# Delta-rule attention inside a fused kernel: 128-token chunks of two batches against 64-token chunks of four batches

### Which function is being tuned?

```python
batch, n_heads, seq, head_dim = (4, 8, 768, 48)

def _attn_ref(q, k, v, beta):
    B, H, S, D = q.shape
    k_n = k / (np.linalg.norm(k, axis=-1, keepdims=True) + 1e-06)
    state = np.zeros((B, H, D, D), dtype=np.float32)
    y = np.zeros_like(q)
    for t in range(S):
        kt, vt, bt = (k_n[:, :, t], v[:, :, t], beta[:, :, t, None])
        y[:, :, t] = np.einsum('bhd,bhde->bhe', q[:, :, t], state)
        v_old = np.einsum('bhde,bhd->bhe', state, kt)
        state = state + bt[:, :, :, None] * np.einsum('bhd,bhe->bhde', kt, vt - v_old)
    return y

def reference(**kwargs):
    attn_out = _attn_ref(**attn_kwargs)
    x = attn_out.transpose(0, 2, 1, 3).reshape(B * S, H * D)   # 3072 x 384
    x = _moe_ref(x=x, **moe_kwargs)              # s * relu(x @ w_in)**2 + b, then @ w_out
    return _moe2_ref(x=x, **moe2_kwargs)         # top-1 routing over 8 experts
```

### What does the change do?

A chunk now has 64 tokens, and a job is one chunk of all four batches: two batches are stacked on the 128 partitions (tokens 0 to 63 from one, 64 to 127 from the other, `ab`), and there are still two units of 8 heads and 12 jobs. Each job now needs the state of the job just before it. The 128x128 matrices of a unit are block-diagonal with two 64x64 blocks, so the refinement has 4 corrections and 3 gathers. The key products are made per 64x64 quadrant into two banks, and the quadrants that stay zero are cleared once. The products with the state, the output products and the state's change are split by `ab`. The small and the large blocks of both units lie in one bank and are one chain with one eviction for each step, in turn on VectorE and ScalarE. The lists `phase` of all engines have a new order; of them TensorE's is shown, without the lines removed.

```diff
     C = 128
-    NC = S // C
-    N = B * H
+    W = 64
+    AB = C // W
+    JOBS = S // W
+    NC = JOBS // 2
+    HG = B // AB
+    U = HG * H
+    N = 2 * U
     DP = 64
     HP = H // 2
     SB, LB = 8, 32
     SMALL_STEPS = SB - 1
     LARGE_STEPS = LB // SB - 1
     BLOCK_STEPS = 2 * LARGE_STEPS + 1
-    REFINE = C // LB + 2
+    REFINE = W // LB + 2
     DELTAS = REFINE - 1
-    HG = 2
+    SMALL_ON_DVE = tuple(range(0, SMALL_STEPS, 2))
+    SMALL_ON_ACT = tuple(range(1, SMALL_STEPS, 2))
 
     with ExitStack() as ctx:
         sb = lambda n, s, t: ctx.enter_context(nc.sbuf_tensor(n, s, t))
@@ -34,32 +40,31 @@
         large_blk = sb("a_large_blk", [C, C], F32)
...
         sumsq = sb("a_sumsq", [C, N], F32)
         norm = sb("a_norm", [C, N], F32)
         normp = sb("a_normp", [C, N], F32)
         rnorm = sb("a_rnorm", [C, N], F32)
         kn = sb("a_kn", [C, N, DP], F32)
-        kx = sb("a_kx", [C, HG * H, DP], F32)
+        kx = sb("a_kx", [C, U, DP], F32)
         vb = sb("a_vb", [C, N, D], F32)
-        ksq = sb("a_ksq", [C, HG * H, D], F32)
-        resid_b = sb("a_resid_b", [C, N, D], BF16)
-        delta = sb("a_delta", [C, DELTAS, N, D], BF16)
...
 
         b_rows = sb("a_b_rows", [C, N // 2, C], F32)
         kT = sb("a_kT", [C, N // 2, C], F32)
@@ -76,20 +81,20 @@
...
+        y_T = sb("a_y_T", [C, HP, 2 * HG, C], F32)
         prep_bank = [ctx.enter_context(nc.psum_tensor(f"a_prep{n}", [C, 512], F32)) for n in range(4)]
         solve_bank = [ctx.enter_context(nc.psum_tensor(f"a_solve{n}", [C, 512], F32)) for n in range(4)]
 
-        once = "made made_v beta_in beta_t".split()
+        once = "made made_v cleared beta_in beta_t".split()
         by_half = "k_in q_in v_in b_in y_stored0 y_stored1".split()
-        by_job = dict(squared=1, b_copied=1, norm_step=3, rooted=1, vb=1, trans_mm=4, trans_out=4, small_dve=SMALL_STEPS,
-                      small_act=SMALL_STEPS)
-        by_group = dict(kx=1, kn=1, kb=1, prod_mm=2, mask_out=4, p_out=4, l_hi=1, l_lo=1, l_small=1, l_offT=1, l_diag=1,
-                        p_ready=1, off_mm=1, off_out=1, small_mm=SMALL_STEPS, small_x=1, block_mm=BLOCK_STEPS,
-                        large_out=LARGE_STEPS + 1, w_out=LARGE_STEPS, large_x=1, sum_mm=REFINE, rb=REFINE, d_mm=REFINE,
+        by_job = dict(squared=1, norm_step=3, rooted=1, vb=1, trans_mm=4, trans_out=4, small_mm=SMALL_STEPS,
+                      small_dve=len(SMALL_ON_DVE), small_act=len(SMALL_ON_ACT), block_mm=BLOCK_STEPS,
+                      large_out=LARGE_STEPS + 1, w_out=LARGE_STEPS)
+        by_group = dict(kx=1, kn=1, kb=1, prod_mm=1, mask_out=4, p_out=4, l_hi=1, l_lo=1, l_small=1, l_offT=1, l_diag=1,
+                        p_ready=1, off_mm=1, off_out=1, small_x=1, large_x=1, sum_mm=REFINE, rb=REFINE, d_mm=REFINE,
                         d_out=REFINE, kv_mm=1, state=1, y_mm=1, y_out=1)
-        jobs_before = dict(norm_step=1, vb=2, kb=2, trans_mm=1, l_lo=1, off_out=1, large_out=1, rb=2, kv_mm=2, state=2, y_out=1)
+        jobs_before = dict(norm_step=1, vb=2, kb=2, trans_mm=1, mask_out=1, p_out=1, l_lo=1, off_out=1, large_out=1, rb=2, kv_mm=2, state=1, y_mm=2, y_out=1)
         s = {n: sem("a_" + n) for n in once}
         sh = [{n: sem(f"a_{n}_{hf}") for n in by_half} for hf in range(2)]
...
-        def products(n, r):
-
-            return prep_bank[2 + r if n == 0 else r]
-
-        def product(n, r, t):
-            return products(n, r)[:, :].rearrange("c (p t n) -> c p t n", p=2, t=2)[:, :, t, :]
-
-        trans_bank = lambda n: prep_bank[(2, 3, 0, 1)[n]]
-        off_bank = lambda i: heads(prep_bank[2 + i][:, :].bitcast(F16), C)
-        sum_bank = lambda i: solve_bank[i][:, :].rearrange("c (p r d) -> c p r d", r=2, d=DP)
+        solve_pair_bank, turn_bank = prep_bank[0], prep_bank[1]
+
+        def product(r, t):
+            return prep_bank[2 + r][:, :].rearrange("c (p t n) -> c p t n", t=2, n=W)[:, :, t, :]
+
+        off_bank = heads(turn_bank[:, :].bitcast(F16), C)
+        small_got = heads(solve_pair_bank[:, 0:U * SB], SB)
+        large_got = heads(solve_pair_bank[:, 0:U * LB], LB)
+        sum_bank = lambda i: heads(solve_bank[i][:, :], DP)
         d_bank = lambda i: solve_bank[HG + i]
         y_bank = lambda i: heads(solve_bank[i][:, :], C)
...
             def load_k(hf, c):
-                for b in range(HG * hf, HG * hf + HG):
-                    sp.dma_start(k_raw[:, gs(b), :], k[b, :, bass.ds(c * C, C), :].rearrange("h p d -> p h d")
-                                 ).then_inc(sh[hf]["k_in"], 16)
+                for ab in range(AB):
+                    sp.dma_start(k_raw[rows(ab), hs(hf), :], k[batches(ab), :, bass.ds(token(hf, c), W), :]
+                                 .rearrange("b h t d -> t (b h) d")).then_inc(sh[hf]["k_in"], 16)
 
...
+            def load_b(hf, c):
+                for ab in range(AB):
                     for r in range(2):
-                        sp.dma_start(paired(q_raw, b)[:, r, :, :], q[b, r * HP:(r + 1) * HP, bass.ds(c * C, C), :]
-                                     .rearrange("h p d -> p h d")).then_inc(sh[hf]["q_in"], 16)
-
-            def load_b(hf, c):
-                for b in range(HG * hf, HG * hf + HG):
-                    for r in range(2):
-                        sp.dma_start(b_rows[DP * r:DP * r + DP, gp2(b), :],
-                                     beta[b, r * HP:(r + 1) * HP, bass.ds(c * C, C)].unsqueeze(0)
-                                     .to_broadcast([DP, HP, C])).then_inc(sh[hf]["b_in"], 16)
+                        sp.dma_start(b_rows[DP * r:DP * r + DP, hf * HG * HP:(hf + 1) * HG * HP, rows(ab)],
+                                     beta[batches(ab), :, bass.ds(token(hf, c), W)].rearrange("b (p r) t -> r (b p) t", r=2)[r]
+                                     .unsqueeze(0).to_broadcast([DP, HG * HP, W])).then_inc(sh[hf]["b_in"], 16)
 
...
-            def scores(job, i, n, r):
-                if job:
-                    hf, c = job
-                    act.wait_ge(sg["prod_mm"][i], count("prod_mm", job, n + 1))
-                    if r == 0:
-                        act.wait_ge(sg["mask_out"][i], count("mask_out", job, 2 * n + 1))
-                    nc.scalar.activation(two(p_T[:, gs(HG * hf + i), :])[:, r, 2 * n:2 * n + 2, :], product(n, r, 1), ACT.Copy
+                                         heads(turn_bank[:, :], C), ACT.Copy).then_inc(sj["trans_out"], 1)
+
+            def scores(job, i, q):
+                if job:
+                    hf, c = job
+                    r, ab = 1 - q // 2, q % 2
+                    act.wait_ge(sg["prod_mm"][i], count("prod_mm", job, 1))
+                    if q == 0:
+                        act.wait_ge(sg["y_mm"][i], count("y_mm", job, 1, 2))
+                    if q >= 2:
+                        act.wait_ge(sg["mask_out"][i], count("mask_out", job, q - 1))
+                    nc.scalar.activation(own(p_T[:, gs(HG * hf + i), :], r, ab), product(r, 1)[rows(ab)], ACT.Copy
                                          ).then_inc(sg["p_out"][i], 1)
 
...
             def small_out(job, n):
                 if job:
                     hf, c = job
-                    act.wait_ge(sg["small_mm"][0], count("small_mm", job, n + 1))
-                    nc.scalar.activation(t_small[:, gs(HG * hf), :], heads(prep_bank[0][:, 0:H * SB], SB), ACT.Copy
-                                         ).then_inc(sj["small_act"], 1)
+                    act.wait_ge(sj["small_mm"], count("small_mm", job, n + 1))
+                    nc.scalar.activation(t_small[:, hs(hf), :], small_got, ACT.Copy).then_inc(sj["small_act"], 1)
 
...
-            def large_out(job, i, n):
-                if job:
-                    hf, c = job
-                    act.wait_ge(sg["block_mm"][i], count("block_mm", job, 2 * n + 1))
-                    nc.scalar.activation(t_large[:, gs(HG * hf + i), :], heads(prep_bank[i][:, 0:H * LB], LB), ACT.Copy
-                                         ).then_inc(sg["large_out"][i], 1)
+                    nc.scalar.activation(l_off[:, gs(HG * hf + i), :], off_bank, ACT.Copy).then_inc(sg["off_out"][i], 1)
+
+            def large_out(job, n):
+                if job:
+                    hf, c = job
+                    act.wait_ge(sj["block_mm"], count("block_mm", job, 2 * n + 1))
+                    nc.scalar.activation(t_large[:, hs(hf), :], large_got, ACT.Copy).then_inc(sj["large_out"], 1)
...
             def update_out(job, i):
                 if job:
                     hf, c = job
                     act.wait_ge(sg["d_mm"][i], count("d_mm", job, REFINE))
-                    nc.scalar.activation(u[:, gs(HG * hf + i), 0:D], heads(d_bank(i)[:, 0:H * D], D), ACT.Copy
-                                         ).then_inc(sg["d_out"][i], 1)
+                    for ab in range(AB):
+                        last = nc.scalar.activation(u[rows(ab), us(i), ab, 0:D], heads(d_bank(i)[rows(ab), 0:H * D], D), ACT.Copy)
```

(243 more changed lines are left out.)

349 lines of the change are left out of this document (134 added, 215 removed).

### What does the profiler show before the change?

One profiled execution on the slowest core, in us unless ns is written; L12 is line 12 of the kernel. 1 busy time (PEld: TensorE's weight loads), 2 busy tenths in 40 slices (PEclk: granted clock), 3 DMA queues, 4 the chain that ended last, 5 costly groups with the idle time before them and its releaser, 6 DMA issues.

```text
span 1043.7 us, 26542 instructions
## 1 busy us (share of the span) xinstructions
PE 989.5 (95%) x10935; PEld 856.9 (82%) x10935; DVE 564.2 (54%) x1077; ACT 482.0 (46%) x988; POOL 323.9 (31%) x292
## 2 busy tenths in 40 slices
PE   4799999999999857999999999999999999999998
PEld 3699999989999846887887878878788798988988
DVE  3677777776776626544343443443446456556524
ACT  2566667666666425433343333433435345433322
POOL 4665565556566410011020020200201822212212
PEclk9899999999999988999999999999999999999995
DMA  7323322333320016110010010100106251355121
GB/s 150 68 61 84 78 62 67 71 84 83 84 69 18 19 49 213 58 54 8 0 61 0 0 60 0 60 0 0 61 1 214 88 177 54 134 181 182 60 101 38
DMA packets 132346, 74.40 MB, mean 71 GB/s; under 512 B 78696, under 2 KB 123760, under 8 KB 132240
## 3 DMA queue, kind: packets, MB, share of 16 engines
q1 hardware_dynamic: 129840, 68.16, 23.4%
q10 hardware_dynamic: 2400, 4.72, 1.2%
HBM read 58.50 MB, written 14.35 MB: 70 GB/s over the span
## 4 chain that ended last, share of the span: by engine, by line
PE 56%; ACT 2%; DVE 2%; DMA 1%; issue 1%; SPq 0%; ACTq 0%; DVEq 0%
PE m_out L1611 29%; PE m_hid L1611 25%; DMA m_raw<-in_moe_w_in_dram 1%; DVE m_act_r L1482 1%; ACT m_x_f L1256 1%; PE m_out L1633 1%; PE m_out L1643 0%; DVE m_g_lo L1485 0%; ACT m_g_hi L1239 0%; DVE m_early_weights L1350 0%; ACT m_act_r L1236 0%; ACT m_early_weights L1213 0%; ACTq L1258 0%; ACT m_early_weights L1275 0%; SPq L1061 0%
## 5 line engine op out<-in xcount | busy, mean ns | idle before, releaser
L1482 DVE SCALAR_TENSOR_TENSOR m_act_r<-m_act_r,m_sb_col 128x512 f32<-128x512 f32 x96 | 81.1, 844 | 136.4 <-ACT m_act_r L1236 136.1
L1185 POOL TENSOR_TENSOR m_early_weights<-m_raw,m_early_weights 128x384 fp32r<-128x384 f32 x56 | 61.1, 1095 | 210.6 <-ACT m_early_weights L1272 210.0
L1171 POOL TENSOR_TENSOR m_sq<-m_x_f 128x512 f32<-128x512 f32 x18 | 20.1, 1132 | 324.5 <-ACT m_x_f L1256 323.7
L1236 ACT ACTIVATE m_act_r<-m_hid 128x512 f32<-128x512 f32 x96 | 57.2, 596 | 133.4 <-PE m_hid L1611 133.4
L1239 ACT ACTIVATE m_g_hi<-m_act_r,m_sb_col 128x512 fp32r<-128x512 f32 x96 | 69.7, 726 | 103.5 <-DVE m_act_r L1482 103.5
L1485 DVE SCALAR_TENSOR_TENSOR m_g_lo<-m_act_r,m_sb_col,m_g_hi 128x512 fp32r<-128x512 f32 x96 | 72.2, 752 | 76.3 <-ACT m_g_hi L1239 76.3
L1611 PE MATMUL m_hid<-m_ex_hi,m_early_weights 128*128 128x512 f32 (+1 forms) x336 | 109.4, 389 | 3.1 <-DVE m_ex_lo L1498 3.1
L1611 PE MATMUL m_hid<-m_x_hi,m_early_weights 128*128 128x512 f32 x288 | 97.2, 399 | 15.5 <-DVE m_x_lo L1356 15.5
L583 DVE TENSOR_TENSOR a_resid_b<-a_vb,a_solve 128x384 bf16<-128x384 f32 x144 | 78.3, 552 | 53.7 <-PE a_solve L810 32.2
L1611 PE MATMUL m_out<-m_early_weights,m_g_hi 128*128 128x384 f32 x400 | 106.9, 349 | 0.0
L1611 PE MATMUL m_out<-m_g_hi,m_early_weights 128*128 128x512 f32 x288 | 97.3, 392 | 1.4 <-DVE m_g_lo L1485 1.4
(11 more groups left out here) (222 smaller groups left out, 2384.4 us busy)
## 6 DMA issues: line engine op xcount, KB each, us to landing
m_raw<-in_moe_w_dram SPq DMA_DIRECT2D x56, 384.0 KB, 6.8
a_b_rows<-in_beta_dram SPq DMA_DIRECT2D x48, 128.0 KB, 3.2
a_k_raw<-in_k_dram SPq DMA_DIRECT2D x24, 192.0 KB, 3.2
a_q_raw<-in_q_dram SPq DMA_DIRECT2D x48, 96.0 KB, 2.8
a_v_raw<-in_v_dram SPq DMA_DIRECT2D x24, 192.0 KB, 3.8
xT_scratch<-a_y_T SPq DMA_DIRECT2D x48, 96.0 KB, 2.1
m_x_raw<-xT_scratch SPq DMA_DIRECT2D x6, 768.0 KB, 4.4
x2T_scratch<-m_x_f ACTq DMA_DIRECT2D x6, 768.0 KB, 3.5
```

Source lines behind the costliest of these rows:

```text
L1171: nc.gpsimd.tensor_tensor(sq[:, min(k, 1), :], x2_f[:, k, :], x2_f[:, k, :], ALU.mult).then_inc(s["x2_sq"], 1)
L1185: nc.gpsimd.tensor_tensor(w1_part(1, f), w1_raw[:, :, c], f32(w1_part(0, f)), ALU.subtract).then_inc(e["w1_lo_ready"], 1)
L1236: nc.scalar.activation(act_r[:, f % RING, :], hid[f % RING][:, :], ACT.Relu).then_inc(s["relu_ready"], 1)
L1482: nc.vector.scalar_tensor_tensor(out=rr, in0=rr, scalar=sb_col[:, 0:1], in1=rr, op0=ALU.mult, op1=ALU.mult).then_inc(s["sq_ready"], 1)
```

### How long did it take before?

| | before |
|---|---|
| median of 3 runs | 1048.07 us (1045.75 to 1049.2) |
| the profiled execution: its own time | 1046.12 us |
| the profiled execution: span of the trace | 1043.7 us |
| granted TensorE clock, mean over the span | 0.976 |
| PE busy over the span | 989.5 us (95%) |
| DVE / ACT / POOL busy | 564.2 / 482.0 / 323.9 us |
| attention: first and last product that reads the state starts at | 43.5 us and 379.2 us |
| first weights of the dense stage are in flight at | 389.04 us |

### What happened to the run time?

Change in run time: +2.8%.

The kernel with the change took 1076.73 us (median of 4 runs, 1075.82 to 1078.16) against 1048.21 us before: a ratio of 1.0277, 95% interval 1.0261 to 1.0293. It is 28.5 us slower. The profiled execution's span is 1074.7 us against 1043.7.

A forecast was written before the change was run, and what follows sets the result against it. TensorE's list was taken to bound attention, some 360 of 1048 us: net 3 us off each 27.4 us phase, twelve times, about 36 us, less waits of 0.5 to 1 us a phase. Forecast 1018 us, range 995 to 1038.

The forecast's parts named there:

- TensorE's list sets the length of a phase, and gets about 3 us shorter: In attention, TensorE is the limit, busy 26.6 of 27 us; a phase of about 27.4 us loses net 3 us.
- Corrections, gathers and sums of deltas: On TensorE, two fewer of each for each of two units: 0.8 + 1.6 + 0.65 = 3.05 us less a phase.
- the small steps: On TensorE, one identity product less in each of 7 small steps, about 0.2 us less a phase.
- The 32-bit products: TensorE's old outputs, state read, key products and state change about cancel: between -1 and +1.5 us.
- the sum: TensorE's savings a phase: 3.05 us, about 0.2, and 32-bit products about cancelling; net 3 of 27.4 us, twelve times.
- TensorE will wait 0.5 to 1 us a phase: In attention, the job's serial state and the merged block chain make TensorE wait somewhere, 0.5 to 1 us a phase.
- the serial chain of a job: Three round trips of about 2.3 us with state read, last correction, update and new state: some 13 us, under 24.
- the block chain: The merged chain of blocks, about 19 us, nearer to the phase's length than the job's 13 us chain.
- The strongest way to the other side is two chains stretching a phase to 28.5 us: In attention, two chains joined by in-order lists stretch a phase to 28.5 us, giving 1062 us; slower overall had chance 0.13.
- The unfilled end gives a little more: At the unfilled end two fewer round trips stand on the chain, a little beyond the about 36 us; no size given.

### Why was the prediction wrong?

The forecast was 1018 us, 30 us faster; measured was 1076.7, 28.5 us slower. Most of the miss lies in the new order of the lists and the waits in them, and not in the 64-token chunks, which did shorten TensorE's own work. **The main cause: the order laid VectorE's 16-bit masks over GpSimd's work, and the two engines then took turns.** A mask of 128x1024 elements took 0.68 us before and a median of 1.42 us after. Three waits added on GpSimd, so that its operations start behind the masks, took the kernel from 1076.7 to 1052.8 us. **The second cause** was a wait of ScalarE, for the output products, in front of its eviction of the transposed queries (the gate): with this wait alone removed 1065.8 us, with both edits 1043.9 us. With GpSimd's squares of the keys moved behind the masks too, which removed nearly all the collisions that were left, it was 1039.1 us, 0.85% under the kernel before.

One full phase took 28.57 us before (156.30 to 184.87) and 30.53 after (210.53 to 241.06). By the distances between starts, TensorE's work at the full clock became about 3.35 us shorter, its waits grew by 4.1 us, and the half clock cost about 1.2 us.

Step by step:

1. *TensorE's list sets the length of a phase, and gets about 3 us shorter.* The shortening was right, although the phase was put at 27.4 us and is 28.46. With the collisions and the gate gone and the clock held at 1.00 by products that nothing reads, one phase (134.59 to 161.41) took 26.82 us, with 1.34 us of those products (24 at 0.056 us) and 0.26 us idle: 25.2 us of work, against 28.57 before. Corrections, gathers and sums of deltas lost 3.15 us (3.05 forecast), and the small steps nothing (0.2 forecast). The 32-bit products lost 0.9 us, within the -1 to +1.5 allowed, and the transposes and large steps gained 0.7, which the sum did not have. The 32-bit products of one unit: key products 1.92 to 1.04 us, state read 0.98 to 0.82, old output 0.98 to 1.08, state change 0.50 to 0.82, new output 0.99 to 1.13. What failed is that the list, after the change, no longer set the length of a phase alone.
2. *TensorE will wait 0.5 to 1 us a phase.* This is the step that failed. It waited 41.3 of 300 us, 4.3 us a phase. The estimate added latencies along the serial chain of a job (13 us) and the block chain (19 us), found both under the phase, and took the durations of all instructions as they were. It never laid the new lists of VectorE and GpSimd side by side. The state's chain was indeed not the limit: the trace has no wait of TensorE's for the new state, and 0.2 us in all of VectorE's for the product that reads it.
3. *The granted clock stays at 1.00.* This was assumed without a word; the half clock was put at nothing. The mean was 0.91 over 50 to 350 us: TensorE was busy 1.23 of 3 us, and then ran at the level of 1.2 GHz for some 3.5 us. With the collisions in place, 34 unread products a phase brought the clock to 0.99 and gained 4.4 us net; with collisions and gate gone, 24 products a phase (1.3 us of work) brought it from 0.93 to 1.00 and gained 5.2 us net. Without them the half clock cost about 1.4 us in one phase of that kernel (26.6 us of work from 136.34 to 163.68, against 25.2), nearly what the products cost. So the clock comes behind the collisions and the gate.
4. *The strongest way to the other side is two chains stretching a phase to 28.5 us.* A phase became 31.27 us, but by collisions and in-order waits, not by latencies of the chains. With three waits added, one removed and one operation moved, the same chains fit into 27.7 us.
5. *The unfilled end gives a little more.* This failed at the start, which the sum put at nothing and which cost 10.1 us: the first state is read at 53.58 us instead of 43.52. The profile shows where. The first transposes start at 18.32 instead of 14.01 us, since VectorE's first operation now waits for all of GpSimd's clears (7.34 instead of 4.32 us) and ScalarE loads a second function table of 1.28 us behind its own clears; the first small block is made at 34.2 instead of 27.8 us, and from there to the first state read are 19.4 instead of 15.7 us. No run takes these parts one by one. The last phases and the rest of the span are 7.1 us shorter, as was thought in kind.

The Trainium skill, in "SBUF — State Buffer", section "Who interferes with whom", says that a VectorE instruction with two inputs in SBUF contends with a GpSimd instruction that reads SBUF, and that with at most one such input, outside the 2-port modes, it does not. The trace agrees on both: the masks (two inputs in SBUF) went from 0.68 to 1.57 us beside GpSimd, while the mask of a product from PSUM kept its 0.42 us before and after. The section also says that "PE and ACT never wait on anyone", which is about access to SBUF and not about semaphores. The trace is in line with it: ScalarE's copy of a delta took 0.49 us before and after.

What stays open: the best kernel run, with collisions and gate gone and the unread products in, took 1033.9 us, still 16 us over the forecast. As an estimate, 10 us of this are the later start and some 13 us (ten phases of 1.3) the unread products themselves, less some 7 us that the end gives back. What decides whether the clock falls behind short waits is not shown. Whether the half clock can be avoided without such products, and how much of the start can be won back, was not tried.

### What carries over to other kernels?

When a change brings a new order, add up the list of the engine that is the limit, and then lay the other engines' new lists side by side: an operation of VectorE with two inputs in SBUF that runs beside one of GpSimd costs the time of both, and a wait in an in-order list delays all that stands behind it. An operation whose least time is nearly as before (715 against 679 ns) but whose median has doubled (1424 against 684 ns) is a sign of a collision, and a wait that only moves the other engine aside is a cheap test: here it took 24 us off. Count the start of the pipeline as a term of its own.

### What did the runs show of the hardware?

- VectorE's 16-bit product of two SBUF tensors and GpSimd's operations that read SBUF took turns here, one whole instruction behind the other. A mask of 0.68 us and a GpSimd select of 1.09 us, each alone, were recorded as 1.56 and 1.54 to 1.59 us side by side: each ended 0.54 us (VectorE) or about 1.0 us (GpSimd) after the other engine's.
- Short waits can slow what follows: after 1.8 us idle in 3 us, in three waits of at most 1.14 us, TensorE ran at 1.2 GHz for some 3.5 us, and eight transposes took 1.03 instead of 0.62 us. Unread products of 0.056 us each in those waits kept 2.4 GHz, and gained 4.4 us net with the collisions in place and 5.2 us with them gone. Idle time alone does not tell it: with 0.74 of 3 us idle the clock fell in one kernel and stayed in another.
- The time of the 32-bit products went with their total work more than with their number. The key products, twice as many of a quarter of the work each, took 1.04 us instead of 1.92 (32 records of 64x64 with 128 columns against 16 of 64x128 with 256). The old output, four times as many of a quarter of the work each, took 1.08 us instead of 0.98 (32 records of 128x64 with 64 columns against 8 of 128x128 with 128).
